# Router logits of five token tiles as VectorE dot products, with a rearranged attention prologue

### Which function is being tuned?

```python
attn = softmax(where(mask, q @ k.T / sqrt(64), -1e9)) @ v
p = domain_probs / (domain_probs.sum(-1, keepdims=True) + 1e-9)
out = sum(p[:, e:e+1] * (relu(x @ w1[e]) @ w2[e]) for e in range(4))   # w1: 512x1024
# routed layer, on x = out
do_compute = x @ w_skip > 0
logits = x[do_compute] @ w_gate                                        # 512x8
e_idx = argmax(logits, axis=1)
gate_w = softmax(logits)[arange, e_idx]
out[do_compute] = x + gate_w * (relu(x @ u1[e_idx]) @ u2[e_idx])
```

### What does the change do?

For tiles 0 to 4 the logits and the skip score are nine products of x (128x512) with one vector each, multiplied and summed by one VectorE instruction. The vectors are loaded to all partitions: the 8 gate rows into `raw`, the skip row into `y_gated`. Tiles 5 to 8 keep turn and logit matmuls. So that `raw` is free for the rows, `u1[1]` is loaded early into a buffer of its own (`raw_b`, at the place of `w1_lo_b`), its high and low parts are made in chunk 0 instead of 1, and `u1[0]` is loaded after the last dot product. In the prologue, turned probabilities alternate between two PSUM banks, one filler stands elsewhere, one fewer is beside the attention steps and two more at the start, the low parts of one pair of outputs are made in another step, and the keys lie in DRAM by tile with their window.

The diff, cut to its core: left out are renumbered semaphore counts (`t` becomes `t - DOTS` for turns and logits) and declarations.

```diff
-    FILL_FIRST, FILL = 9, 1
+    FILL_FIRST, FILL = 11, 1
...
+        def dots(t, e0, *positions):
+            for n, pos in enumerate(positions):
+                at.setdefault(pos, []).append(("dot", t, e0 + n))
+        y1, y2 = Y0 + FC, Y0 + 2 * FC
+        if c == 0:
+            for i in range(KC):
+                at.setdefault(Y0 + 3 * i, []).append(("weights", 2, i))
+            dots(0, 0, *range(y1, y1 + E2 + 1))
+            put(y2 + 2, "logits", 0)
+            put(y2 + 6, "rank", 0)
+            dots(1, 0, *range(y2 + 4, y2 + 8))
         if c == 1:
-            for i in range(KC):
-                at.setdefault(Y0 + 3 + 6 * i, []).append(("weights", 2, i))
-        for i in range(CT):
-            t = CT * c + i - 1
-            start = Y0 + FC * i if i else 0
-            if t < 0:
-                continue
-            if 0 <= t - 2 < LATE - 2:
-                put(start + 1, "rank", t - 2)
-            if t >= 1 and t != LATE:
-                put(start + 1, "logits", t - 1)
-            put(start + 1, "turn", t)
-            if t == LATE - 1 or t == NT - 2:
-                put(start + 4, "rank", t - 1)
-                if t == NT - 2:
-                    at[start + 4].append(("match", t - 1))
-                put(start + 4, "logits", t)
-                put(start + 6, "rank", t)
+            dots(1, 4, 0, 0, 1, 1, 2)
+            put(3, "logits", 1)
+            dots(2, 0, 4, 4, 5, 5, 6, 6, 7, 7, Y0)
+            put(6, "rank", 1)
+            put(Y0 + 2, "logits", 2)
+            put(Y0 + 6, "rank", 2)
+            dots(3, 0, *range(y1, y1 + E2 + 1))
+            put(y2 + 2, "logits", 3)
+            put(y2 + 6, "rank", 3)
+            dots(4, 0, *range(y2 + 3, y2 + 8))
+        if c == 2:
+            dots(4, 5, 0, 0, 1, 1)
+            put(1, "turn", DOTS)
+            put(2, "logits", 4)
+            put(4, "rank", 4)
+            put(4, "logits", DOTS)
+            put(6, "rank", DOTS)
+            put(y1 + 1, "turn", LATE)
+            put(y2 + 1, "logits", LATE)
+            put(y2 + 1, "turn", LATE + 1)
+            put(y2 + 4, "rank", LATE)
+            at[y2 + 4].append(("match", LATE))
+            put(y2 + 4, "logits", LATE + 1)
+            put(y2 + 6, "rank", LATE + 1)
         return at
     def w1_order(g):
...
+        return g, 2 * E1 + 1 if isinstance(g, int) and g == E1 else g * 2 + 1
...
+        route_rows = raw[:].rearrange("p i f -> p (i f)").rearrange("p (e d) -> p e d", e=E2)
...
+        with ExitStack() as staged:
+            sb("place_hi_b", [P, KC, F], scope=staged)
+            raw_b = sb("raw_b", [P, RING, F], scope=staged)
...
+        def turned_probs(r):
+            bank = ps_y[:, 1, :] if r < EARLY and r % 2 else ps_t[:]
+            return bank[:, 0:HALVES * P]
         def compact_outputs(xt, r):
...
                 for j in range(2):
                     load_queries(sp, t, j)
-                lo = max(0, n0 - WINDOW)
-                sp.dma_start(kt[:, b, :, lo - (n0 - WINDOW):KEYS],
-                             k[:, lo:n0 + P].rearrange("(a p) n -> p a n", p=P)).then_inc(keys_landed[b], 16)
+                sp.dma_start(kt[:, b].rearrange("p a n -> p (a n)"),
+                             k[:, t].rearrange("p a n -> p (a n)")).then_inc(keys_landed[b], 16)
             def load_values(t):
...
+            sp.wait_ge(xt_split, NPAIR)
+            weights(u1, 1, ring=raw_b, landed=third_landed)
...
-            for t in range(CT):
+            sp.wait_ge(w2_split, E1 * KC)
+            sp.dma_start(route_rows.rearrange("p e d -> p (e d)"),
+                         w_rows[0:E2, :].rearrange("e d -> (e d)").unsqueeze(0).broadcast_to([P, E2 * D])
+                         ).then_inc(rows_landed, 16)
+            sp.wait_ge(ys_gated, 1)
+            sp.dma_start(y_gated[:], w_rows[E2, :].unsqueeze(0).broadcast_to([P, D])).then_inc(skip_landed, 16)
+            for t in range(2 * CT):
                 store(t)
-            for i in range(KC):
-                weights(u1, 0, (w1_split, E1), pieces=(i,))
-                if i < CT:
-                    store(CT + i)
+            sp.wait_ge(top_ready, DOTS)
+            weights(u1, 0)
             sp.wait_ge(h_ready, E1 * CHUNKS * FC + MORE_BLOCKS)
             weights(u2, 1, pieces=(0, 1), ring=raw_third, landed=third_landed)
...
+                    h = g_no + E1 if streamed else w1_order(g_no)[1]
+                    if isinstance(g_no, int) and g_no == E1 + 1:
+                        ring, landed, h = raw_b, third_landed, 0
                     dst, done = w1_hi[which][:, j, :], w1_hi_done
                 else:
                     if streamed:
                         ring, landed, h = raw_more, more_landed, g_no - (E1 + 2)
                     elif isinstance(g_no, int) and g_no == E1 + 1:
-                        ring, landed, h = raw_third, third_landed, 0
+                        ring, landed, h = raw_third, third_landed, 1
                     else:
                         h = w2_order(g_no)[1]
                     dst, done = w2_hi[which][:, 2 * j:2 * j + 2, :].rearrange("p j d -> p (j d)"), w2_hi_done
...
-                copy(prob_t[:, r % 2].rearrange("p s n -> p (s n)"), ps_t[:, 0:HALVES * P]).then_inc(pt_copied, 1)
+                copy(prob_t[:, r % 2].rearrange("p s n -> p (s n)"), turned_probs(r)).then_inc(pt_copied, 1)
             def first_half(j):
...
                     normalise(r)
-                if p < PROLOGUE - 1:
+                if p == EARLY - 1:
+                    r = -1
+                elif p == EARLY:
+                    r = p - LAG - 3
+                elif p < PROLOGUE - 1:
                     r = p - LAG - 2
                 else:
                     r = p - LAG - 1
...
             def route(stage, t):
                 if stage == "logits":
-                    dve.wait_ge(logits_ready, t + 1)
-                    count(d.max(out=top[:], in_=ps_s[:, 0, 0:E2]))
-                    link(d.tensor_copy(logits[:], ps_s[:, 0, 0:E2 + 1]))
+                    if t < DOTS:
+                        dve.wait_ge(dve_step, steps[0])
+                        link(d.max(out=top[:], in_=logits[:, 0:E2]))
+                    else:
+                        dve.wait_ge(logits_ready, t - DOTS + 1)
+                        count(d.max(out=top[:], in_=ps_s[:, 0, 0:E2]))
+                        link(d.tensor_copy(logits[:], ps_s[:, 0, 0:E2 + 1]))
                     d.tensor_scalar(neg_top[:], top[:, 0:1], -1.0, None, ALU.mult).then_inc(top_ready, 1)
                     count(d.max_index(out=top_at[:], in_max=top[:], in_values=logits[:, 0:E2]))
                     link(d.tensor_scalar(active[:, t:t + 1], logits[:, E2:E2 + 1], 0.0, None, ALU.is_gt))
...
+            def dot(t, e):
+                if t == 0 and e == 0:
+                    dve.wait_ge(rows_blank, 16 * -(-(ROWS // P) // BLANKS))
+                    dve.wait_ge(rows_landed, 16)
+                    dve.wait_ge(skip_landed, 16)
+                if e == 0:
+                    dve.wait_ge(y_added, NT * (E1 - 1) + t + 1)
+                row = route_rows[:, e, :] if e < E2 else y_gated[:]
+                dve.wait_ge(dve_step, steps[0] - 1)
+                product = ps_o[:] if steps[0] % 2 else xg[:, 0:D]
+                count(d.tensor_tensor_reduce(out=product, in0=x[:, t, 0:D], in1=row, scale=1.0, scalar=0.0,
+                                             op0=ALU.mult, op1=ALU.add, accum_out=logits[:, e:e + 1]))
             def match(t):
...
                 pe.wait_ge(probs_normal, 2 * r + 2)
-                if r >= 1:
+                if 2 <= r < EARLY:
+                    pe.wait_ge(pt_copied, r - 1)
+                elif r >= EARLY:
                     pe.wait_ge(pt_copied, r)
                 for half in range(HALVES):
-                    last = turn(ps_t[:, P * half:P * half + P], prob[:, (2 * r + half) % BUFFERS, :], ident[:])
+                    last = turn(turned_probs(r)[:, P * half:P * half + P], prob[:, (2 * r + half) % BUFFERS, :], ident[:])
                 last.then_inc(pt_ready, 1)
             def attention(p):
                 if p < EARLY or PROLOGUE <= p < NPAIR:
                     scores(p)
-                if p < PROLOGUE:
+                if p <= EARLY:
                     fill(FILL)
                 r = p - LAG
                 if 0 <= r < EARLY or PROLOGUE - LAG <= r < NPAIR:
...
                     last.then_inc(pv_done, 1)
+                if p == EARLY + 1:
+                    fill(FILL)
...
     E1, E2 = moe_w1.shape[0], moe2_w1.shape[0]
+    window = P // 2
+    columns = np.maximum(P * np.arange(N // P)[:, None] + np.arange(-window, P)[None, :], 0)
+    k_tiles = k.transpose(1, 3, 0, 2).reshape(H * HD // P, P, N)[:, :, columns].transpose(1, 2, 0, 3)
     arrays = {
         "q": q.transpose(1, 3, 0, 2).reshape(H * HD // P, P, N // P, P).transpose(1, 2, 0, 3),
-        "k": k.transpose(1, 3, 0, 2).reshape(H * HD, N),
+        "k": k_tiles,
```

(57 more changed lines are left out.)

### Where does the old version spend its time?

The page is one execution under the profiler, slowest core; times in us unless marked ns, Lnnn a source line. Parts: engine busy times, 40 slices in busy tenths (PEclk is TensorE's granted clock), DMA queues, the critical chain, the costliest instruction groups (busy, mean ns, idle before and its releaser), DMA issues.

```text
span 629.2 us, 9696 instructions
## 1 busy us (share of the span) xinstructions
PE 616.4 (98%) x3433; PEld 550.0 (87%) x3434; DVE 292.0 (46%) x760; ACT 245.1 (39%) x520; POOL 75.3 (12%) x121
## 2 busy tenths in 40 slices
PE   7999999999999999999999999999999999999995
PEld 6889999898989898989999998989888888888884
DVE  5576556524512124412124332354567744771681
ACT  5765546422401013301103121222335764863771
POOL 6660000000000000000000000010111311221221
PEclk9999999999999999999999999999999999999999
DMA  8744134007999995210001231042467857693541
GB/s 283 221 124 120 54 99 136 35 1 224 233 240 234 257 257 180 75 61 0 0 0 66 73 128 51 18 136 87 178 241 270 275 147 245 220 355 68 168 157 22
DMA packets 51314, 90.27 MB, mean 143 GB/s; under 512 B 13128, under 2 KB 17736, under 8 KB 51280
## 3 DMA queue, kind: packets, MB, share of 16 engines
q1 hardware_dynamic: 47088, 82.15, 43.4%
q0 software_dynamic: 3520, 7.53, 4.8%
q10 hardware_dynamic: 672, 0.15, 0.1%
HBM read 64.15 MB, written 27.08 MB: 145 GB/s over the span
## 4 chain that ended last, share of the span: by engine, by line
PE 96%; DVE 1%; ACT 1%; DMA 1%; issue 1%; POOL 0%; SPq 0%; DVEq 0%; POOLq 0%; ACTq 0%
PE ps_y L1181 31%; PE ps_h L1181 31%; PE ps_y L1270 11%; PE ps_h L1270 10%; PE ps_s L1079 2%; PE ps_o L1124 2%; PE ps_s L1285 2%; PE ps_s L1158 1%; PE ps_t L1094 1%; PE ps_h L1205 1%; PE ps_t L1259 1%; DMA qz<-q 1%; PE ps_t L1146 1%; ACT prob L635 0%; PE ps_h L1067 0%
## 5 line engine op out<-in xcount | busy, mean ns | idle before, releaser
L708 ACT ACTIVATE ht_hi<-ps_h 128x384 fp32r<-128x384 f32 (+1 forms) x104 | 48.6, 467 | 238.4 <-PE ps_h L1181 231.5
L1181 PE MATMUL ps_h<-xt_hi,w_hi_a 128*128 128x384 f32 (+1 forms) x400 | 130.7, 327 | 0.0
L1181 PE MATMUL ps_h<-xt_hi,w_lo_a 128*128 128x384 f32 (+1 forms) x400 | 129.4, 324 | 0.0
L1181 PE MATMUL ps_h<-xt_lo,w_hi_a 128*128 128x384 f32 (+1 forms) x400 | 129.3, 323 | 0.0
L1181 PE MATMUL ps_y<-w_hi_a,ht_hi 128*128 128x512 f32 x288 | 114.6, 398 | 0.0
L1181 PE MATMUL ps_y<-w_hi_a,ht_lo 128*128 128x512 f32 x288 | 112.6, 391 | 0.0
L1181 PE MATMUL ps_y<-w_lo_a,ht_hi 128*128 128x512 f32 x288 | 112.4, 390 | 0.0
L939 DVE SCALAR_TENSOR_TENSOR ht_lo<-ps_h,ht_hi 128x384 fp32r<-128x384 f32 (+1 forms) x104 | 54.7, 526 | 119.1 <-ACT ht_hi L708 118.9
L1181 PEld LDWEIGHTS ps_h<-xt_hi,w_hi_a 128*128 128x128 f32 x400 | 75.3, 188 | 0.5 <-DVE ht_lo L939 0.2
L1181 PEld LDWEIGHTS ps_h<-xt_lo,w_hi_a 128*128 128x128 f32 x400 | 75.4, 188 | 0.3
L1181 PEld LDWEIGHTS ps_h<-xt_hi,w_lo_a 128*128 128x128 f32 x400 | 75.3, 188 | 0.0
(11 more groups left out here) (176 smaller groups left out, 829.7 us busy)
## 6 DMA issues: line engine op xcount, KB each, us to landing
raw<-u SPq DMA_DIRECT2D x36, 512.0 KB, 4.8
x_sorted<-xg SPq DMA_DIRECT2D x4, 4112.0 KB, 44.6
raw<-w SPq DMA_DIRECT2D x32, 512.0 KB, 4.3
x<-u SPq DMA_DIRECT2D x24, 512.0 KB, 5.6
vt<-v SPq DMA_DIRECT2D x17, 256.0 KB, 2.9
xg<-x_sorted POOLq DMA_DIRECT2D x13, 257.0 KB, 5.2
kt<-k SPq DMA_DIRECT2D x8, 384.0 KB, 4.5
x_sorted<-xg SPq DMA_DIRECT2D x1, 2313.0 KB, 44.4
```

Of the source, the lines that this page charges most:

```text
L708: a.activation(ht_hi[:, pos, 0:P * tiles], ps_h[:, pos % 2, 0:P * tiles], ACT.Relu).then_inc(h_hi_done, 1)
L1181: ins = mm(dst, hi_lo[l], rhs_hi_lo[r], start=(first and n == 0), stop=(last and n == 2))
```

### What were the times without the change?

| what | value |
|---|---|
| median of 3 runs | 631.36 us (630.97 to 631.39) |
| the profiled execution's own time | 630.76 us |
| its span | 629.2 us |
| PE busy | 616.4 us (98%), 3433 instructions |
| DVE busy | 292.0 us (46%) |
| ACT busy | 245.1 us (39%) |
| POOL busy | 75.3 us (12%) |
| chain that ended last | PE 96%, DVE 1%, ACT 1%, DMA 1%, issue 1% |
| TensorE's first wait for queries | 0.7 us, once |
| turn matmuls (L1146), logit matmuls (L1158) | 5.0 us x32, 9.2 us x72 |

### What was expected?

The prediction took TensorE to bound the kernel, busy for 98% of the span. Its terms summed as 631.4 - 6.0 + 3.6 - 1.0 = 628.0 us, leaning to 627.6 us, range 624.3 to 630.6.

### Faster or slower?

Change in run time: -1.1%.

The changed kernel takes 624.51 us, median of 5 runs (624.03 to 624.58), against 631.36 us (630.97 to 631.49): 6.85 us less, ratio 0.989 with a 95% interval of 0.9879 to 0.9901. The forecast was 627.6 us, 624.3 to 630.6: right in direction, 3.1 us too high, and inside the range by only 0.2 us at its lower end.

A forecast was written before the change was run, and what follows sets the result against it.

The forecast's parts named there:

- The work taken away: Last dense expert, TensorE: five tiles lose logit matmuls and turn, 5 x 1.20 = 6.0 us saved, all on the path.
- The new waits for VectorE: Last dense expert: low parts come late in chunk 1 block 2 and chunk 2 blocks 2 and 5, 3.6 us.
- the layout: VectorE's work laid out by position, chunk 0's down part to chunk 2's start: 62 us in some 57 us.
- The prologue: Second bank saves most of 0.9 us of waits, fillers about cancel, shorter later waits give some tenths: 1.0 us gained.

### Why was the prediction right in direction and 3 us too high?

The main cause of the gain is that TensorE, the engine that makes 95% of the chain of waits, has less to do: with the turns and logit matmuls of the five tiles put back beside the dot products, their results unused, the kernel took 631.19 us, the time of before, though all else of the change was in it.

**The work taken away: right, slightly under-sized (6.0 us forecast, 6.5 us measured).** The forecast read 1.20 us from the start of one tile's logit matmuls to the expert matmul behind the next tile's turn. The chain of the kernel before counts more for the same pair (start us, us, what), and the timeline shows what was left out:

```profile
384.69 0.79 PE ps_s L1158 x8
385.48 0.49 PE ps_t L1146 x4
```

```profile
384.29 0.40 PE L1181 MATMUL ps_y<-w_hi_a,ht_lo 128*128 128x512 f32 x1
...
386.04 0.40 PE L1181 MATMUL ps_y<-w_lo_a,ht_hi 128*128 128x512 f32 x1
386.27 0.40 PE L1181 MATMUL ps_y<-w_hi_a,ht_lo 128*128 128x512 f32 x1
```

That is 1.28 us a tile. By the starts it is 1.30 us: from 384.29 to 386.04 us there are 1.75 us, and two of these matmuls one behind the other take 2 x 0.23. The matmul behind the turn, at 385.73, holds the next one 0.31 us instead of 0.23, which the forecast didn't count. From the update of x of tile 0 in the last dense expert to that of tile 7, the changed kernel needs 6.51 us less, 1.30 us a tile. With the router's part of the change alone the kernel took 625.08 us, 6.1 us less. A sixth tile gave 1.36 us more.

**The new waits for VectorE: the step that was mis-sized (3.6 us forecast, none measured).** The forecast laid VectorE's queue out by position and found more work than time, 62 us in 57, with TensorE waiting at block 2 of chunks 1 and 2. The idea of the layout was right; the lengths put into it were not. It used 0.73 us for a dot product, and the shown durations for low parts, updates and weight pieces. In the trace of the changed kernel a dot product is shown with 0.69 us and the next instruction starts 0.61 us after it; a low part of 0.56 us frees the queue after 0.48 us, an update of 0.75 us after 0.66, a weight piece of 1.22 us after 1.14. With these in the forecast's own sum VectorE has 54 us of work (an estimate: 45 x 0.61 for the dot products, 13 x 0.48 for the low parts, 6 x 0.66 for the updates, 4 x 1.14 for the weight pieces and 12 for picking the experts), which fits into the 57 us. The dot products alone make 45 x 0.12 = 5.4 us of the difference, more than the whole surplus of 5 us.

That it was the lengths, and no hidden slack of TensorE, is shown by making them longer. With a small copy behind each dot product, so that they stood 0.71 us apart and the same sum gives 59 us, TensorE lost 0.93 us in the last dense expert, and the kernel took 625.27 us. At 0.78 us apart the sum is 62 us, as in the forecast, TensorE lost 3.2 us, near the 3.6 forecast, and the kernel took 627.47 us. So the first wait comes somewhere between 0.61 and 0.71 us a dot product; by the sum about 0.06 us each is left ((57 - 54) / 45, an estimate). What the layout had wrong even so is which wait grows first: the largest was for the picked expert, at the rank matmul, not for a low part.

The Trainium skill, in "VectorE: DVE Perf Modes" under "The DRAIN you can't avoid", says that the next operation doesn't start until the pipe is empty, and in the same place that a next one that isn't held starts earlier. This trace agrees with the second: the next starts 0.07 us before the shown end of a dot product of 0.68 us.

**The prologue: right in sign, over-sized (1.0 us forecast, 0.4 us measured).** The prologue's changes in the kernel before, alone, gave 630.70 against 631.15 us. The forecast took the whole wait for turned probabilities (0.9 us) as gained. With the second bank taken out of the changed kernel again, and the low parts that had been moved put back, the first expert's matmuls started 1.0 us later, counted from the first query matmul, and 0.5 us later than in the kernel before. So these two save 1.0 us, and the new places of the fillers, with the keys by tile, cost 0.5 us without them, as one more wait of 0.6 us for the copy; which of the parts does how much was not tried. In the changed kernel the waits for the copy at the turns, 0.9 us before, are gone, but those for the normalised probabilities grew from 0.8 to 1.2 us. No cost of the 2 fillers at the start can be seen: with 9 instead of 11 the first expert matmul came 0.1 us later, less than the 0.2 us between two profiles of one kernel, and the wait for queries was 1.1 instead of 0.3 us.

**The sum again:** 631.4 - 6.5 + 0 - 0.4 = 624.5 us, what was measured. The direction was earned: the largest term was right within a tenth. That the range still held the time is in part luck: a whole term of 3.6 us was not there, and its lower end lies 0.2 us below what was measured.

### What carries over to other kernels?

Where one engine fills the span, move its small work to one that is half idle, and price the move by start-to-start times in that engine's queue, not by shown durations: 0.12 us too much on each of 45 instructions made most of the step from "fits" to "3.6 us of waits". Then find how far the queue is from its first wait by lengthening the moved work a little; here less than 0.1 us a piece was left, and yet a sixth tile fitted where the queue had room (beside the up blocks of the last chunk), once a weight piece no longer stood before the last update of x: 622.87 us. A wait that is taken away early in a chain of short steps can be given back in part at the next link; here about half of 0.9 us stayed as gain.

### What did the runs show of the hardware?

- VectorE instructions that don't wait for each other overlap in the trace: a product and sum over 128x512 is shown with 684 ns (SBUF) or 694 ns (PSUM as output), and the next starts 612 ns after it. The read of its sum (109 ns shown) starts at the same moment as the next instruction and adds nothing to the spacing.
- With both operands in SBUF, of 4 bytes each, the product and sum takes 1.05 ns a column (684 ns for 512 columns, 157 ns for 8). The Trainium skill, in "Vector Engine (DVE) Microarchitecture Reference" under "Points that are easy to get wrong", says that `S2S2D2_STT` with two non-bf16 SBUF sources halves throughput. No run here shows it: the trace doesn't tell whether the product has that form, and none has it with one source elsewhere. The nearest, another operation, is the x update with one source in PSUM, shown with 751 ns for 512 columns.
- A copy of 64 columns between two dot products set them 0.10 us further apart, one of 192 columns 0.17 us: 0.07 us for 128 columns, about 0.5 ns a column, half the price of the product.
- Eight matmuls of 9 columns cost the chain 0.79 us, 0.10 us each, though each is shown with 255 ns (mean).
